# Matmuls without a use in two waits of TensorE, and a new order of the first two chunks, in a float32 kernel of gated and rational layers

## What was changed

A function `unused` makes matmuls of 384 columns, from weights that are already in SBUF, into `acc2_tail`, which nothing has used yet and whose first real matmul starts it anew. 18 of them stand ahead of the first real matmul, behind two waits (the first gate weights rounded, the tail block of the convolution done); 20 stand between the first down tile of chunk 1 and `up_gate(1, 1, 0)`. Besides, the lists of PE, ACT, DVE and POOL for chunks 0 and 1 have a new order; no operation is added there or left out. The list for chunks 2 to 15 and the drain stay. For the first rational pairs DVE's list has `denominator(1, 1, 0)` ahead of `cubic(1, 1, 1)`, and ACT's has `square(1, 1, 1)` behind `log(1, 1, 0)`.

```diff
@@ -372,6 +372,12 @@
                     nc.tensor.matmul(acc2_tail[:], weights[:, 2 * P:2 * d_model], low, start=False, stop=last)
                     nc.tensor.matmul(acc2_main[:], weights[:, 0:P], low, start=False, stop=last).then_inc(down2_done, 1)
 
+            def unused(passes):
+
+                for _ in range(passes):
+                    nc.tensor.matmul(acc2_tail[:, 0:G_TILES * P], up_high[:, 0:P], up_high[:, 0:G_TILES * P],
+                                     start=True, stop=True)
+
             def up_gate(i, w, b):
                 if is_chunk(i):
                     k = w * G_TILES + b
@@ -389,6 +395,10 @@
                         weights_split(split_count("val", int(k >= G_TILES)))
                     up(i, w, VAL_PLACES[b], d_ff1 + k * P, x0).then_inc(val_ready, 1)
 
+
+            pe.wait_ge(w_high_done, 1)
+            pe.wait_ge(conv0_tail_step, taps)
+            unused(18)
             up_gate(0, 0, 0)
             up_gate(0, 0, 1)
             up_gate(0, 0, 2)
@@ -403,30 +413,30 @@
             down_gated(0, 0, 0)
             up_val(0, 1, 2)
             down_gated(0, 0, 1)
+            down_gated(0, 0, 2)
             up_gate(0, 2, 0)
-            down_gated(0, 0, 2)
             up_gate(0, 2, 1)
             up_gate(0, 2, 2)
             down_gated(0, 1, 0)
-            down_gated(0, 1, 1)
             up_val(0, 2, 0)
             up_val(0, 2, 1)
+            down_gated(0, 1, 1)
+            down_gated(0, 1, 2)
             up_val(0, 2, 2)
             up_gate(0, 3, 0)
             up_gate(0, 3, 1)
-            down_gated(0, 1, 2)
             up_gate(0, 3, 2)
             up_val(0, 3, 0)
+            up_val(0, 3, 1)
             down_gated(0, 2, 0)
-            up_val(0, 3, 1)
+            down_gated(0, 2, 1)
             up_val(0, 3, 2)
-            down_gated(0, 2, 1)
             down_gated(0, 2, 2)
             down_gated(0, 3, 0)
             down_gated(0, 3, 1)
             up_gate(1, 0, 0)
+            down_gated(0, 3, 2)
             up_gate(1, 0, 1)
-            down_gated(0, 3, 2)
             up_gate(1, 0, 2)
             up_val(1, 0, 0)
             up_val(1, 0, 1)
@@ -434,6 +444,8 @@
             up_h(1, 1, 0)
             up_h(1, 1, 1)
             down_gated(1, 0, 0)
+
+            unused(20)
             up_gate(1, 1, 0)
             up_gate(1, 1, 1)
             up_gate(1, 1, 2)
@@ -445,21 +457,22 @@
             down_gated(1, 0, 1)
             down_gated(1, 0, 2)
             down_gated(1, 1, 0)
-            down_gated(1, 1, 1)
-            down_gated(1, 1, 2)
+            down_fraction(1, 1, 0)
             up_gate(1, 2, 0)
             up_gate(1, 2, 1)
+            down_gated(1, 1, 1)
             up_gate(1, 2, 2)
             up_val(1, 2, 0)
             up_val(1, 2, 1)
             up_val(1, 2, 2)
             up_h(1, 3, 0)
             up_h(1, 3, 1)
-            down_fraction(1, 1, 0)
+            down_gated(1, 1, 2)
             down_fraction(1, 1, 1)
             down_gated(1, 2, 0)
             down_gated(1, 2, 1)
             up_gate(1, 3, 0)
+            down_gated(1, 2, 2)
             up_gate(1, 3, 1)
             up_gate(1, 3, 2)
             up_val(1, 3, 0)
@@ -467,7 +480,6 @@
             up_val(1, 3, 2)
             up_h(2, 0, 0)
             up_h(2, 0, 1)
-            down_gated(1, 2, 2)
             down_fraction(1, 2, 0)
 
             def chunk(i):
@@ -717,94 +729,94 @@
             round_weights("gate", 1)
 
             sigmoid(0, 0, 0)
+            round_weights_main("val", 1)
             sigmoid(0, 0, 1)
-            round_weights_main("val", 1)
-            sigmoid(0, 0, 2)
             round_weights_tail("val", 1)
             round_gated(0, 0, 0)
+            sigmoid(0, 0, 2)
             round_weights_main("out1", 0)
             round_gated(0, 0, 1)
             round_weights_tail("out1", 0)
+            sigmoid(0, 1, 0)
+            round_gated(0, 0, 2)
             round_weights_main("in", 0)
-            sigmoid(0, 1, 0)
             sigmoid(0, 1, 1)
-            round_gated(0, 0, 2)
...
             copy_x1_part(1)
             sigmoid(1, 0, 0)
+            round_x1_main(1)
             sigmoid(1, 0, 1)
-            round_x1_main(1)
             sigmoid(1, 0, 2)
             round_x1_tail(1)
             round_gated(1, 0, 0)
+            round_gated(1, 0, 1)
             magnitude(1, 1, 0)
             slope(1, 1, 0)
             magnitude(1, 1, 1)
             slope(1, 1, 1)
-            round_gated(1, 0, 1)
             square(1, 1, 0)
-            square(1, 1, 1)
+            round_gated(1, 0, 2)
             log_table()
             log(1, 1, 0)
-            round_gated(1, 0, 2)
+            square(1, 1, 1)
             sigmoid_table()
             sigmoid(1, 1, 0)
             sigmoid(1, 1, 1)
             sigmoid(1, 1, 2)
             log_table()
             exp(1, 1, 0)
+            round_gated(1, 1, 0)
             log(1, 1, 1)
-            round_gated(1, 1, 0)
-            exp(1, 1, 1)
             magnitude(1, 2, 0)
             slope(1, 2, 0)
             slope(1, 2, 1)
             magnitude(1, 2, 1)
             round_gated(1, 1, 1)
+            square(1, 2, 0)
             round_gated(1, 1, 2)
-            square(1, 2, 0)
+            exp(1, 1, 1)
+            log(1, 2, 0)
             square(1, 2, 1)
-            log(1, 2, 0)
             sigmoid_table()
             sigmoid(1, 2, 0)
             sigmoid(1, 2, 1)
             sigmoid(1, 2, 2)
             log_table()
+            log(1, 2, 1)
             exp(1, 2, 0)
-            log(1, 2, 1)
+            round_gated(1, 2, 0)
+            round_gated(1, 2, 1)
             magnitude(1, 3, 0)
             slope(1, 3, 0)
-            round_gated(1, 2, 0)
+            magnitude(1, 3, 1)
             slope(1, 3, 1)
-            magnitude(1, 3, 1)
-            round_gated(1, 2, 1)
+            square(1, 3, 0)
             round_gated(1, 2, 2)
-            square(1, 3, 0)
             exp(1, 2, 1)
+            log(1, 3, 0)
             square(1, 3, 1)
-            log(1, 3, 0)
             sigmoid_table()
             sigmoid(1, 3, 0)
             sigmoid(1, 3, 1)
...
@@ -1000,9 +1012,9 @@
             split_gated(1, 0, 1)
             split_gated(1, 0, 2)
             split_gated(1, 1, 0)
+            low_fraction(1, 1, 0)
             split_gated(1, 1, 1)
             split_gated(1, 1, 2)
-            low_fraction(1, 1, 0)
             low_fraction(1, 1, 1)
             split_gated(1, 2, 0)
             split_gated(1, 2, 1)
@@ -1242,88 +1254,88 @@
             gate(0, 0, 1)
             gate(0, 0, 2)
             split_weights_main("out1", 0)
+            conv_tap(1, 0)
             split_weights_tail("out1", 0)
-            conv_tap(1, 0)
+            conv_tap(1, 1)
+            conv_tap(1, 2)
             gate(0, 1, 0)
             gate(0, 1, 1)
-            conv_tap(1, 1)
-            conv_tap(1, 2)
+            gate(0, 1, 2)
             conv_tap(1, 3)
-            split_weights_main("in", 0)
...
+            sum_x1_tail(1)
+            split_x1_main(1)
             split_weights_tail("out2", 0)
-            sum_x1_tail(1)
+            split_x1_tail(1)
             gate(1, 0, 0)
-            split_x1_main(1)
-            split_x1_tail(1)
-            conv_tap(2, 1)
             gate(1, 0, 1)
             gate(1, 0, 2)
+            conv_tap(2, 0)
+            conv_tap(2, 1)
             conv_tap(2, 2)
             quadratic(1, 1, 0)
             cubic(1, 1, 0)
             quadratic(1, 1, 1)
+            denominator(1, 1, 0)
             cubic(1, 1, 1)
-            denominator(1, 1, 0)
+            denominator(1, 1, 1)
             conv_tap(2, 3)
-            denominator(1, 1, 1)
             conv_tap(2, 4)
             gate(1, 1, 0)
             high_fraction(1, 1, 0)
             gate(1, 1, 1)
             gate(1, 1, 2)
             product(1, 1, 0)
+            rest(1, 1, 0)
             quadratic(1, 2, 0)
             cubic(1, 2, 0)
             quadratic(1, 2, 1)
+            denominator(1, 2, 0)
             cubic(1, 2, 1)
-            denominator(1, 2, 0)
             high_fraction(1, 1, 1)
             denominator(1, 2, 1)
-            rest(1, 1, 0)
             product(1, 1, 1)
+            conv_tap(2, 5)
+            rest(1, 1, 1)
             gate(1, 2, 0)
             gate(1, 2, 1)
+            gate(1, 2, 2)
             high_fraction(1, 2, 0)
-            gate(1, 2, 2)
-            rest(1, 1, 1)
             product(1, 2, 0)
             quadratic(1, 3, 0)
             cubic(1, 3, 0)
             quadratic(1, 3, 1)
+            denominator(1, 3, 0)
             cubic(1, 3, 1)
-            denominator(1, 3, 0)
-            conv_tap(2, 5)
+            high_fraction(1, 2, 1)
             denominator(1, 3, 1)
+            product(1, 2, 1)
+            rest(1, 2, 0)
             conv_tap(2, 6)
-            high_fraction(1, 2, 1)
-            rest(1, 2, 0)
-            product(1, 2, 1)
             gate(1, 3, 0)
             gate(1, 3, 1)
             gate(1, 3, 2)
```

(58 more changed lines are left out.)

## The program it belongs to

```python
out = np.einsum('hk,bskhg->bshg', w, x_unf)      # 2 x 4096 tokens
x = out.reshape(B * S, D)                        # D = 192
gate = 1.0 / (1.0 + np.exp(-(x @ w_gate)))       # 192 -> 1536
x = gate * (x @ w_val) @ w_out                   # 1536 -> 192
h = x @ w_in                                     # 192 -> 2048
P = a[0] + a[1] * h + a[2] * h2 + a[3] * h3
Q = 1.0 + np.abs(b[0]) * np.abs(h) + np.abs(b[1]) * h2
out = (P / (Q + 1e-6)) @ w_out                   # 2048 -> 192
```

## Baseline

| | |
|---|---|
| median of 3 runs | 1311.95 us (1310.11 to 1312.54) |
| profiled execution | 1310.99 us, span 1309.2 us |
| busy: PE, DVE, ACT, POOL | 1259.6, 1252.4, 1105.6, 658.4 us (96%, 96%, 84%, 50%) |
| PE in the chain that ended last | 87% of the span |
| stretch 0 to 16 us: PE busy | 0.08 us |
| stretch 20.5 to 71.5 us: PE busy, DVE busy | 51.00 and 40.32 us of 51 |
| stretch 77.5 to 82 us: granted clock of PE | 0.51 |
| stretch 160 to 200 us: PE busy, DVE busy | 39.96 and 39.40 us of 40 |
| stretch 300 to 1230 us: PE busy, DVE busy | 926.25 and 907.05 us of 930 |
| one rational pair on DVE: cubic (L1172), denominator (L1154) | 1277 and 1277 ns |

### Profiler output for the unedited kernel

How to read it: one execution, slowest core, us unless ns; L and a number is a source line. 1 busy time by engine, 2 the same in 40 slices (tenths; PEclk the granted TensorE clock), 3 DMA queues, 4 the chain that set the end, 5 groups by cost and what they waited for, 6 DMA issues and landing times.

```text
span 1309.2 us, 16870 instructions
## 1 busy us (share of the span) xinstructions
PE 1259.6 (96%) x5440; PEld 1022.5 (78%) x5440; DVE 1252.4 (96%) x1201; ACT 1105.6 (84%) x1278; POOL 658.4 (50%) x337
## 2 busy tenths in 40 slices
PE   5989999999999999999999999999999999999866
PEld 4868888788888888888887888878888888888654
DVE  7779999999999999999999999999999999989998
ACT  6579888888988888898988888888898888888773
POOL 1425555455556456456455455555455545554433
PEclk9989999999999999999999999999999999999898
DMA  8000000000000000000000100000000000000000
GB/s 225 25 1 21 2 13 21 9 25 0 25 7 12 20 5 27 0 12 20 8 24 0 32 0 12 20 8 24 0 21 12 12 20 0 20 1 13 1 13 12
DMA packets 15960, 23.66 MB, mean 18 GB/s; under 512 B 2240, under 2 KB 10048, under 8 KB 15936
## 3 DMA queue, kind: packets, MB, share of 16 engines
q1 hardware_dynamic: 14160, 21.30, 5.7%
q10 hardware_dynamic: 1776, 2.06, 0.7%
HBM read 13.13 MB, written 6.29 MB: 15 GB/s over the span
## 4 chain that ended last, share of the span: by engine, by line
PE 87%; DVE 8%; issue 3%; ACT 1%; POOL 1%; DMA 0%; SPq 0%; DVEq 0%; POOLq 0%; ACTq 0%
PE up_ps L304 11%; PE up_ps L305 10%; PE up_ps L306 10%; PE up_ps L307 10%; PE up_ps L308 10%; PE acc_main L311 7%; PE acc_main L312 7%; PE acc_main L314 7%; PE acc_tail L313 7%; PE acc_tail L315 7%; DVE denom L1201 1%; DVE numer L1164 1%; DVE denom L1191 1%; DVE denom L1154 1%; DVE numer L1172 1%
## 5 line engine op out<-in xcount | busy, mean ns | idle before, releaser
L983 POOL TENSOR_TENSOR frac_low<-denom,seed 128x1024 fp32r<-128x1024 f32 x126 | 377.3, 2994 | 526.9 <-DVE denom L1201 524.9
L974 POOL TENSOR_TENSOR gated_low<-gated,gated_high 128x512 fp32r<-128x512 f32 x192 | 264.1, 1392 | 109.6 <-ACT gated_high L658 109.6
L304 PE MATMUL up_ps<-x_high,up_high 128*128 128x512 f32 x640 | 254.8, 398 | 34.6 <-DVE x_low L1233 15.9
L305 PE MATMUL up_ps<-x_high,up_low 128*128 128x512 f32 x640 | 251.7, 393 | 0.0
L306 PE MATMUL up_ps<-x_low,up_high 128*128 128x512 f32 x640 | 251.4, 393 | 0.0
L307 PE MATMUL up_ps<-x_tail_high,up_tail 128*128 128x512 f32 x640 | 251.0, 392 | 0.0
L308 PE MATMUL up_ps<-x_tail_low,up_tail 128*128 128x512 f32 x640 | 250.8, 392 | 0.0
L678 ACT ACTIVATE numer<-up_ps,coef 128x1024 f32<-128x1024 f32 x128 | 154.4, 1206 | 34.2 <-PE up_ps L308 30.7
L1164 DVE TENSOR_TENSOR numer<-up_ps,numer 128x1024 f32<-128x1024 f32 x128 | 156.2, 1220 | 24.6 <-ACT seed L669 18.6
L669 ACT ACTIVATE seed<-up_ps,coef 128x1024 f32<-128x1024 f32 x128 | 142.6, 1114 | 41.3 <-PE up_ps L308 27.9
L304 PEld LDWEIGHTS up_ps<-x_high,up_high 128*128 128x128 f32 x640 | 121.5, 190 | 69.5 <-DVE denom L1154 21.4
(11 more groups left out here) (87 smaller groups left out, 2254.7 us busy)
## 6 DMA issues: line engine op xcount, KB each, us to landing
x_raw<-x_chunks SPq DMA_DIRECT2D x16, 393.0 KB, 3.1
out_chunks<-out_main SPq DMA_DIRECT2D x16, 256.0 KB, 2.1
tail_twice<-conv SPq DMA_DIRECT2D x60, 64.0 KB, 2.0
out_chunks<-tail_part SPq DMA_DIRECT2D x16, 128.0 KB, 2.3
numer<-w_out SPq DMA_DIRECT2D x1, 1536.0 KB, 8.5
seed<-w_out ACTq DMA_DIRECT2D x1, 1152.0 KB, 14.5
denom<-w_in SPq DMA_DIRECT2D x2, 512.0 KB, 4.7
denom<-w_gate SPq DMA_DIRECT2D x1, 576.0 KB, 5.8
```

Of the source, the lines that this page charges most:

```text
L304: nc.tensor.matmul(acc, up_high[:, cols], x["high"][:], start=True, stop=False)
L305: nc.tensor.matmul(acc, up_low[:, cols], x["high"][:], start=False, stop=False)
L974: nc.gpsimd.tensor_tensor(gated_low[:, b], gated[:, b], gated_high[:, b], ALU.subtract).then_inc(gated_low_done, 1)
L983: nc.gpsimd.tensor_tensor(ring(frac_low, j, 2, LOW_RING), ring(denom, j), ring(seed, j), ALU.mult).then_inc(frac_low_done, 1)
```

## A guess before measuring

PE was taken to set the end from its first matmul on, so only its idle and slow stretches ahead could be saved. 2.0 + 2.1 + 0.8 = 4.9 us off 1311.95 gave 1307.0 us, range 1303.5 to 1310.5.

## Measured

New time over old: 0.9966, so close to no change.

The kernel after takes 1306.69 us (median of 6, 1305.54 to 1307.42) beside 1311.51 us before (6 runs): 4.8 us less, ratio 0.9966 with a 95% interval of 0.9955 to 0.9977. In its profiled execution, 1306.37 us, the span is 1304.6 us, 4.6 less than before.

What follows compares the result with a forecast made beforehand.

Steps and rivals of the forecast that it cites:

- The first fill: Ahead of the first real matmul: 18 unused matmuls end by 14.2 us, saving 2.0 us if the clock stays up.
- The order of chunk 0: Chunk 0's instruction lists: no term in the sum; the range left room for more gained by the order.
- The first pairs: At PE's 4.94 us denominator wait: restart 1.3 us sooner at full rate, third tile near 79.8 us; 2.1 of 3.3 stay.
- The wait of 0.8 us for a gated rest: PE's later wait, after the first rational pairs: may go with the new order, 0.8 us.
- The way to the other side: Behind the first 18: clock falls, DVE starts the loop worse, new waits of some 6 us, 1314 us; slower 0.06.

## Afterwards

### Why the prediction was right, and which of its terms were not

The prediction, 1307.0 us and faster, was met by 1306.7. The main cause of the 4.8 us is the new order of the lists, more than the unused matmuls: with the order alone the kernel took 1308.1 us, 2.9 us less than before; with both fills (the unused matmuls in PE's two waits) in the old order it took 1309.1, 1.9 less. The forecast had put nearly the whole sum on the two waits with fills. Its terms were off in both directions, and that they cancelled to within 0.3 us is luck. In what follows a tile is an up tile of five matmuls of 512 columns, counted from the first, and the pair wait is PE's wait for the denominators of the first two rational pairs, 4.94 us before.

- **The first fill, 2.0 us if the clock stays up.** It did not stay up. The 18 end at 13.53 us, 2.28 us ahead of x; the clock is down to 0.66 of full speed on average between 16 and 20.5 us, and the third tile starts 0.66 us sooner. Of nine traces with 18 unused matmuls at the start three kept the clock, over gaps of 1.30, 1.50 and 1.71 us, and gained 1.9 to 2.2 us at the third tile; six lost it, over gaps of 1.92 to 2.38 us, and gained 0.4 to 0.7. With 30 instead of 18, which end 0.18 us ahead of x, PE lies 0.9 us further ahead at 200 us and the kernel took 1305.8 us, with a spread (1305.1 to 1306.1) that overlaps that of the kernel after (1305.5 to 1307.4). The condition had been named in the prediction as a risk and priced as if it held; the most mis-sized term is this one, 0.7 for 2.0.
- **The order of chunk 0, which the sum left out.** The tiles from the fifth to the last one ahead of the pair wait gain another 0.9 us, and 0.8 with the order alone. The sum had no term for it; only its range left room for more gained by the order. The new order removes small pauses of PE of 0.1 to 0.2 us each: from the 31st up tile to the 34th, the last ahead of the pair wait, it is 3.78 us before and 3.40 after.
- **The first pairs: PE restarts 1.3 us sooner, but the third tile needs the second pair, so that 2.1 of 3.3 us stay.** The mechanism is as told: PE restarts 1.1 us sooner (beyond the lead that it already has) and waits 1.22 us more, ahead of the third tile behind the wait, for the second denominator. The stretch brought 1.6 us. Which of the two parts brings it is not as told. With the first pair's denominator behind the second cubic again, PE restarted at 76.3 instead of 74.8 us, that third tile still came at 78.72 against 78.65, and 0.6 us were lost only in the next tiles, where PE waits 0.45 us for a gate product. With the order and no second fill the stretch brings 1.57 us in one trace, and 0.33 in another with the same wait, as the clock came back sooner or later behind it. With the fill in the old order it brings 2.03 us, of which 1.2 are left six tiles later. So either part alone can bring most of it, and they don't add up.
- **The wait of 0.8 us for a gated rest, which may go with the new order.** It went, and it was worth more than its length: 1.2 us between the same two up tiles. With the down tiles of PE alone put back in their old order the wait came back and the kernel took 1308.1 us, 1.4 more than after.
- **The way to the other side: the clock falls behind the first fill, DVE starts the loop in a worse phase, and new waits of some 6 us appear.** The clock did fall, and no such waits followed: the lead of 4.35 us at 200 us is 4.2 at 1170. A danger of another kind and of less than half that size is near. Four copies by DMA, which lay out the tail channels of chunk 2's x twice, land only some 0.5 us before ACT reads them at 122.2 us. In the traces with one fill left out the slowest of them took 3.4 instead of 2.0 us, ACT waited 0.9 us for them and over 1 us was lost in chunk 2; with the last convolution tap of chunk 2 moved one operation back on DVE's list ACT waited 1.8 us, 2.0 us were lost in the trace, and the kernel took 1308.0 us. In the traces of the kernel after it doesn't happen.

The terms as measured in the trace are 0.7 + 0.9 + 1.6 + 1.2 = 4.4 us, and 4.35 us is what PE lies ahead at 200 us. With the order alone it is 3.28 us. From there on PE is busy 1019.6 of 1020 us, up to the drain, so that the lead arrives at the end; the spans differ by 4.6 us.

The number of slow matmuls behind a wait isn't fixed. The same wait of 3.84 us was followed by a clock that was back within 3 to 4 us in one trace and after more than 5 in another. The Trainium skill, "TensorE: Matmul & The Clock Gate", section "What's actually happening", says that what releases the clock isn't reset when the kernel starts, so that the number of slow matmuls varies from run to run and shouldn't be fitted. The traces agree that it varies, with 0.33 and 1.57 us gained over the same tiles.

### What to carry to other kernels

Don't count on a fill that ends early. Here the clock was lost in six gaps of 1.92 to 2.38 us behind it and kept in three of 1.30 to 1.71. Size the fill so that it ends when the awaited operand lands: 30 unused matmuls that left 0.18 us, and in another trace none, both brought the third tile 1.7 us sooner. Ahead of a stretch in which one engine is busy without a break, count every pause of that engine, also those of 0.1 us and those which another order of its own instructions removes: here the new order brought more than the fills. When two changes each seem to be worth nothing beside a third, look in both traces for a transfer that just fails to land in time. Moving up the operation ahead of that transfer should buy slack, but here its gain lay within the spread.

### What the runs showed that was not expected

- The clock fell in a gap of 2.28 us, with matmuls without a break for 5.1 us ahead of it. An earlier rise makes the fill itself shorter (5.03 to 6.10 us for the same 18) and the gap behind it longer. In the nine traces the six with fills of 5.03 to 5.49 us lost the clock again, and the three of 5.71 to 6.10 us kept it.
- A block of instructions fetched by DMA (0.02 MB, 7.2% of the engines' time in that microsecond) fell on small copies in both traces with one fill left out, where ACT had to wait 0.9 us for them. The slowest copy took 3.4 us from issue to landing there, 2.0 us in the three traces looked at in which no such block passed beside it, and 2.5 us with the tap moved up, where the block fell on the first copies. Whether the block is the cause wasn't tried.
- The same convolution tap of DVE took 2.09 us one place later on the list, after 1.01 us, and the cause is open.
- Half a clock costs little where another engine sets the pace, but not nothing: ahead of the drain (the calls behind chunk 15), with DVE busy 9.4 of the next 10 us, 28 more unused matmuls brought 0.9 us of span in the trace and 1.5 us in the median, 1304.9 instead of 1306.4 us.
